# The first expert's w1 split inside the attention loop, with its low parts made by GpSimd

**Profiler page.** The page is one execution under the profiler, slowest core; times in us unless marked ns, Lnnn a source line. Parts: engine busy times, 40 slices in busy tenths (PEclk is TensorE's granted clock), DMA queues, the critical chain, the costliest instruction groups (busy, mean ns, idle before and its releaser), DMA issues.

```text
span 577.0 us, 10698 instructions
## 1 busy us (share of the span) xinstructions
PE 537.4 (93%) x3959; PEld 489.3 (85%) x3960; DVE 373.1 (65%) x924; ACT 296.7 (51%) x705; POOL 51.1 (9%) x63
## 2 busy tenths in 40 slices
PE   1659997899999989999999999999999999999996
PEld 0327765699999989999999998888888888999996
DVE  5999999978888897988888876443321221222221
ACT  5656556865555667788777764433232121322322
POOL 1000000002121151000000000530020000200101
PEclk9877898999999989999999999999999999999999
DMA  8999032599322146666776649620010000100000
GB/s 312 286 390 340 17 123 79 177 236 300 83 73 74 33 128 213 244 195 218 257 259 210 228 126 62 160 83 0 1 55 1 0 1 0 57 1 1 28 1 27
DMA packets 46324, 73.31 MB, mean 127 GB/s; under 512 B 16521, under 2 KB 38793, under 8 KB 45385
## 3 DMA queue, kind: packets, MB, share of 16 engines
q1 hardware_dynamic: 44360, 67.97, 38.4%
q0 software_dynamic: 1920, 4.75, 2.6%
HBM read 55.76 MB, written 16.97 MB: 126 GB/s over the span
## 4 chain that ended last, share of the span: by engine, by line
PE 74%; DVE 18%; DMA 4%; ACT 2%; issue 1%; POOL 0%; SPq 0%; DVEq 0%; POOLq 0%; ACTq 0%
PE psum L1394 26%; PE psum L1364 13%; PE psum L1131 11%; PE psum L1188 11%; DVE region L372 4%; PE psum L908 4%; DMA region<-x_rows 3%; PE psum L709 3%; PE psum L859 3%; DVE region L377 3%; PE psum L910 2%; DVE region L425 2%; DVE queries L425 1%; DVE region L336 1%; DVE region L438 1%
## 5 line engine op out<-in xcount | busy, mean ns | idle before, releaser
L1409 DVE TENSOR_TENSOR ga<-ga,psum 128x512 f32<-128x512 f32 (+1 forms) x48 | 26.6, 554 | 124.4 <-PE psum L1394 124.4
L1413 ACT ACTIVATE gh<-ga 128x512 fp32r<-128x512 f32 (+1 forms) x48 | 25.2, 525 | 83.3 <-DVE ga L1409 83.3
L1407 ACT ACTIVATE ga<-psum 128x512 f32<-128x512 f32 (+1 forms) x48 | 23.6, 491 | 73.5 <-PE psum L1394 73.4
L1131 PE MATMUL psum<-xh,w1h 128*128 128x224 f32 x192 | 53.5, 279 | 1.6 <-DVE xl L1014 1.6
L1188 PE MATMUL psum<-hh,w2h 128*128 128x224 f32 x192 | 53.7, 280 | 0.0
L1131 PE MATMUL psum<-xl,w1h 128*128 128x224 f32 x192 | 53.5, 278 | 0.0
L1131 PE MATMUL psum<-xh,w1l 128*128 128x224 f32 x192 | 53.4, 278 | 0.0
L1188 PE MATMUL psum<-hh,w2l 128*128 128x224 f32 x192 | 52.6, 274 | 0.0
L1188 PE MATMUL psum<-hl,w2h 128*128 128x224 f32 x192 | 52.6, 274 | 0.0
L1394 PE MATMUL psum<-yh,wah 128*128 128x512 f32 (+1 forms) x144 | 48.8, 339 | 0.0
L1394 PE MATMUL psum<-yl,wah 128*128 128x512 f32 (+1 forms) x144 | 48.8, 339 | 0.0
(11 more groups left out here) (200 smaller groups left out, 1466.9 us busy)
## 6 DMA issues: line engine op xcount, KB each, us to landing
raw<-w SPq DMA_DIRECT2D x14, 1536.0 KB, 6.6
sorted_x<-region SPq DMA_DIRECT2D x8, 579.0 KB, 14.5
queries<-qk SPq DMA_DIRECT2D x4, 1152.0 KB, 25.0
xrow<-sorted_x SPq DMA_DIRECT2D x7, 579.0 KB, 6.8
region<-x_rows SPq DMA_DIRECT2D x14, 288.0 KB, 3.5
queries<-w SPq DMA_DIRECT2D x2, 1536.0 KB, 15.2
x_rows<-region SPq DMA_DIRECT2D x5, 576.0 KB, 3.5
region<-a SPq DMA_DIRECT2D x2, 1152.0 KB, 9.3
```

What stands on the lines that cost most here:

```text
L1131: m = nc.tensor.matmul(bank[HB0 + f % 4][:, 0:cols], wx[:, c, f * P:(f + 1) * P], xx[:, c, 0:cols], start=c == 0 and i == 0, stop=c == KC ...
L1407: m = act.done(ss.activation(x, ba[:, 0:w], ACT.Copy))
L1409: m = dve.done(tt(x, x, bb[:, 0:w], ALU.mult))
L1413: m = act.done(ss.activation(h_, x, ACT.Copy))
```

**Timings so far.**

- median of 3 runs: 578.24 us (578.06 to 579.7)
- profiled execution, span: 577.0 us
- TensorE (PE) busy: 537.4 us, 93%
- VectorE (DVE) busy: 373.1 us, 65%
- ScalarE (ACT) busy: 296.7 us, 51%
- GpSimd (POOL) busy: 51.1 us, 9%
- attention loop, second half: about 156 to 204.6 us of the span
- first expert's hidden layer: 210.5 to 220.4 us of the span

**Reference program.**

```python
def _attn_ref(q, k, v, a_re, a_im) -> np.ndarray:       # B, H, S, D = 2, 8, 768, 48
    ...
    for t in range(S):
        ar, ai = (a_re_n[:, :, t, :, None], a_im_n[:, :, t, :, None])
        new_re = ar * S_re - ai * S_im
        new_im = ar * S_im + ai * S_re
        kv = np.einsum('bhd,bhe->bhde', k[:, :, t], v[:, :, t])
        S_re, S_im = (new_re + kv, new_im)
        y[:, :, t] = np.einsum('bhd,bhde->bhe', q[:, :, t], S_re)
    return y.astype(np.float32)

def _moe_ref(x, w_gate, w1, w2, capacity) -> np.ndarray:   # N, D, E, F = 1536, 384, 8, 1024; capacity 384
    logits = x @ w_gate
    expert_idx = np.argmax(logits, axis=1)
    ...
    for i in range(N):
        e = expert_idx[i]
        if counts[e] < capacity:
            disp[e, counts[e]] = x[i]
    ...
    h = np.maximum(np.einsum('ecd,edf->ecf', disp, w1), 0.0)
    y = np.einsum('ecf,efd->ecd', h, w2)
    for i in range(N):
        if keep[i]:
            out[i] = gate_w[i] * y[expert_idx[i], pos[i]]
    return out.astype(np.float32)

def _moe2_ref(x, w_a, w_b, w_out) -> np.ndarray:           # d_ff 1536
    a = x @ w_a
    b = x @ w_b
    return (a * b @ w_out).astype(np.float32)
```

**Patch.** The eight pieces of the first expert's `w1` are no longer split behind the loop. In its second half, at every even unit from the 17th on, ScalarE copies one high part after the unit's `y` (`w1_high`); in the odd unit behind it GpSimd subtracts for the low part (`w1_low`), where VectorE did it before. The tiles `w1h` and `w1l` lie in the half of the turned queries that the loop's first half has used up (`AT_Q`), and stay there for all experts. What lay there, the first expert's rows and the tiles of the late gather, moves to the half of the turned keys that is used up as well (`AT_X`). Behind the loop the three pieces of `x` are split without pieces of `w1` between them. The load of the second expert's `w1` waits for the last piece of GpSimd instead of VectorE.

```diff
--- before.py
+++ after.py
@@ -637,7 +637,7 @@
             AT_XS2 = AT_Z[1] + TAU * ROW
             XS = [flat(at, XSN, L).rearrange("p (x c) -> p x c", c=C2) for at in (AT_XS, AT_XS + XSN, AT_XS2)]
             lgp = [flat(AT_XS2 + XSN + i * H * E, H * E, L).rearrange("t (h e) -> t h e", e=E) for i in range(2)]
-            AT_ROWS = AT_Q + P // 8 * L
+            AT_ROWS = AT_X
             rows_0 = flat(AT_ROWS, XT_N * ROW).rearrange("p (i c) -> p i c", c=ROW)
             slots = flat(AT_ROWS + XT_N * ROW, CAP, L)
             AT_LATE = -(-(AT_ROWS + XT_N * ROW + CAP) // 8) * 8
@@ -645,7 +645,9 @@
             hot = [exact[:, i * CAP:(i + 1) * CAP] for i in range(2)]
             late_h, late_l = ([exact[:, 2 * CAP + (2 * i + k_) * DM:2 * CAP + (2 * i + k_ + 1) * DM] for i in range(2)]
                               for k_ in range(2))
-            assert AT_LATE + 2 * CAP + 4 * DM <= AT_Q + P // 2 * L
+            assert AT_LATE + 2 * CAP + 4 * DM <= AT_X + P // 2 * L and 2 * KC * F <= P // 2 * L
+            w1h, w1l = (nc.alloc_sbuf_tensor_at(n_, [P, KC, F], F32R, offset=region_at + 4 * (AT_Q + i * KC * F))
+                        for i, n_ in enumerate(("w1h", "w1l")))
             assert AT_XS + 2 * XSN <= AT_Z[1] and AT_XS2 + XSN + 2 * H * E <= AT_VW[0]
             assert AT_VW[0] >= AT_Z[2] + 3 * W
 
@@ -918,6 +920,24 @@
                 m_lgp[t] = act.done(ss.activation(lgp[t % 2][:, h0:h0 + YB, :], y[:, :, D:DE], ACT.Copy))
                 m_yx[n] = act.done(ss.activation(X[:, t, h0 * D:(h0 + YB) * D].rearrange("t (h d) -> t h d", d=D),
                                                  y[:, :, 0:D], ACT.Copy))
+
+            m_w1h, m_w1 = [], []
+            raw_w1 = raw_0[0].rearrange("p (c f) -> p c f", c=KC)
+
+            def w1_high(f):
+
+                if f == 0:
+                    nc.scalar.wait_ge(s_w1, 16)
+                    act.wait(m_y[NUNIT // 2 - 1])
+                cut = slice(f * P, (f + 1) * P)
+                m_w1h.append(act.done(ss.activation(w1h[:, :, cut], raw_w1[:, :, cut], ACT.Copy)))
+
+            def w1_low(f):
+
+                cut = slice(f * P, (f + 1) * P)
+                pool.wait(m_w1h[f])
+                m_w1.append(pool.done(g.tensor_tensor(w1l[:, :, cut], raw_w1[:, :, cut], w1h[:, :, cut].bitcast(F32),
+                                                      ALU.subtract)))
 
             def first_rows():
                 sp.wait_ge(pe.sem, m_y[NUNIT // 2 - 1][1])
@@ -963,7 +983,11 @@
                     place_chunk(done)
                 if more and n % GB:
                     state_out(n - 1)
+                if n > NUNIT // 2 and n % GB:
+                    w1_low((n - NUNIT // 2) // GB)
                 queried(n)
+                if n >= NUNIT // 2 and n % GB == 0:
+                    w1_high((n - NUNIT // 2) // GB)
                 if n % GB == 0 and n and done != LATE - 1:
                     ranks(done)
                     if done >= LATE:
@@ -993,12 +1017,13 @@
             exp_r, exp_l = ExitStack(), ExitStack()
             PADN = N + CAP
             raw = [sb(f"raw{i}", [P, KC * F], F32, at=ctx, side="right") for i in (1, 0)][::-1]
-            w1h, w1l = (sb(n_, [P, KC, F], F32R, at=exp_r, side="right") for n_ in ("w1h", "w1l"))
+            raw_at = nc.sbuf_top
             xh, xl = (sb(n_, [P, KC, CAP], F32R, at=exp_r, side="right") for n_ in ("xh", "xl"))
             xrow = sb("xrow", [P, XT_N, ROW], F32, at=exp_r, side="right")
-            used = 2 * KC * (F + CAP) + XT_N * ROW
-            assert 2 * KC * F2 <= used <= 3 * KC * F2 - GF * KC * P
-            sb("apart", [P, 4 * KC * F2 - used], F32, at=exp_r, side="right")
+            w1_at = region_at + 4 * AT_Q
+            sb("apart_w1", [P, (nc.sbuf_top - w1_at) // 4], F32, at=exp_r, side="right")
+            assert nc.sbuf_top <= w1_at
+            sb("apart", [P, 4 * KC * F2 - (raw_at - nc.sbuf_top) // 4], F32, at=exp_r, side="right")
             w2h, w2l = (sb(n_, [P, NF, DM], F32R, at=exp_r, side="right") for n_ in ("w2h", "w2l"))
             raw1 = raw[0][:, :].rearrange("p (c f) -> p c f", c=KC)
             raw2 = raw[1][:, :].rearrange("p (f n) -> p f n", f=NF)
@@ -1013,9 +1038,8 @@
                 dve.wait(m)
                 return dve.done(tt(dst_l, src, z32(dst_h), ALU.subtract))
 
-            def piece1(f, at_first=False):
-                src = raw_0[0].rearrange("p (c f) -> p c f", c=KC) if at_first else raw1
-                return [x[:, :, f * P:(f + 1) * P] for x in (w1h, w1l, src)]
+            def piece1(f):
+                return [x[:, :, f * P:(f + 1) * P] for x in (w1h, w1l, raw1)]
 
             def piece2(f, at_first=False):
                 src = raw_0[1].rearrange("p (f n) -> p f n", f=NF) if at_first else raw2
@@ -1034,8 +1058,7 @@
             pe_done, dve_done = (pe, pe_chunks, False), (dve, dve_chunks, False)
             act.wait(m_y[NUNIT - 1], *z_done.values())
             dve.wait(*z_done.values())
-            nc.scalar.wait_ge(s_w1, 16)
-            m_w1, m_x0 = [], []
+            m_x0 = []
             dve.done(vv.memset(one8, 1.0))
             dve.wait(m_tl)
             D_(vv.tensor_scalar(kept, rk, float(CAP), None, ALU.min))
@@ -1043,18 +1066,15 @@
             D_(tt(fst, cumk, kept, ALU.subtract))
             dve.done(vv.tensor_copy(first[:], fst))
             m_first = dve.done(vv.tensor_copy(nkept[:], kept))
-            for f in range(NF):
-                m_w1.append(split(*piece1(f, True)))
-                if f == 2:
-                    for c in range(KC):
-                        act.wait(m_part_x[c])
-                        m_x0.append(split(xh[:, c, :], xl[:, c, :], rows_bank[c][:, 0:CAP]))
-                    act.wait(pe_done, dve_done)
+            for c in range(KC):
+                act.wait(m_part_x[c])
+                m_x0.append(split(xh[:, c, :], xl[:, c, :], rows_bank[c][:, 0:CAP]))
+            act.wait(pe_done, dve_done)
             sp.wait_ge(pe.sem, pe_chunks)
             sp.wait_ge(dve.sem, dve_chunks)
             sp.wait_ge(s_sc, 16 * TAU)
             load_rows(1)
-            sp.wait_ge(dve.sem, m_w1[-1][1])
+            sp.wait_ge(pool.sem, m_w1[-1][1])
             load1(1)
 
 
```

**Outcome.** Change in run time: +1.8%.

The changed kernel takes 588.25 us (median of 4, 584.31 to 590.95) beside 578.97 us before (median of 4 now, with one run more than the 578.24 us ahead): a ratio of 1.0177, 95% interval 1.0140 to 1.0215. It is 1.8% slower. The traced execution of it, the fastest of the four, has a span of 583.0 us against 577.0 us.

The account below looks back on a forecast made before the run. The prediction took TensorE to bound the loop's second half, with a short serial chain behind it. An earlier first expert (-1.3 us) and the clock (-1.7 us) sum to -3.0 us: 575.3 us, range 574.2 to 577.8.

Parts of the forecast that it names:

- The step that failed: Loop's second half: eight ScalarE copies, some 0.42 us each, and eight GpSimd subtractions are added; TensorE waits for neither.
- The length: Loop's second half: each of the eight GpSimd subtractions was estimated to take 1.2 to 1.5 us.
- the strongest way to the other side: Half loop: GpSimd's subtractions hold VectorE up for their whole length; kernel ends near 580.5 us; 0.12 for slower.
- The holding: Half loop: VectorE held some 10 us by eight subtractions, against its roughly 5 us of idle time.
- the gains set against it: Behind the loop: 1.3 us from an earlier first expert and 1.7 us from the clock, 3.0 us together.
- The gain behind the loop: Between loop and first expert: without three w1 low parts before x's, TensorE starts near 209.2, 1.3 us earlier.
- The clock: First expert's matmuls: with the 1.56 us gap cut to some 0.3, the clock stays up, giving back 1.7 us.

**Why the prediction was wrong.**

The forecast was 575.3 us, 3 us less than before; the kernel took 588.25 us beside 578.97.

**The main cause.** The kernel became slower because GpSimd's subtractions of the low parts block VectorE's small comparison that makes the one-hot row of a chunk. It takes 0.28 us on average before and 1.38 us when a subtraction runs; it ends 0.03 us behind the subtraction. VectorE, with 8.5 of 9.6 us busy, had about 0.6 us of room in each pair of units; blocked for 1.1 us it sets the pace, and a pair takes 6.08 us instead of 5.6 (or instead of 4.9 to 5.0, where pairs were shorter). Six pairs so cost 5.05 us, and one more held comparison behind the loop 1.13 us. With seven of the eight subtractions waiting for the comparison, and nothing else changed, the pairs had their old pace again and the kernel took 580.87 us instead of 588.25; the one subtraction left in its place still held its comparison, for 1.56 us.

**The step that failed** was that GpSimd, since it is mostly idle, would do this work beside the loop and TensorE would wait for neither it nor ScalarE. For ScalarE it was right: with its eight copies alone in the loop a pair took 5.57 us. For GpSimd the idle share of the engine was the wrong thing to read. The length was overestimated even (1.2 to 1.5 us forecast, 1.00 us measured); what it costs is what it holds up on another engine. The prediction named this as the strongest way to the other side, with 580.5 us and 0.12 for all slower outcomes. The mechanism was the one that it describes there, VectorE held for the subtractions' whole length. The holding was priced nearly right: 10 us less 5 us of VectorE's idle time, where the trace has 6.2 us. What made that outcome too small were the gains set against it: 3.0 us, where the trace has 0.83 us saved and 1.2 us lost by the clock.

**The gain behind the loop** was right in kind and too large. Forecast 1.3 us for taking three pieces of `w1` out of the way of `x`; measured 0.83 us (2.05 us from the last gather to the first expert, 2.88 before), and 0.86 us in the kernel with all subtractions at gaps. The first high part takes 0.50 us and not 0.42, the low part 0.57 and not 0.5, and 0.3 us pass from the low part's end to the first matmul, which the forecast left out.

**The clock** was the second step that failed. The forecast took 1.7 us of the first expert's layer as a price of the 1.56 us gap before it, to be given back. In the changed kernel the layer took 11.11 us instead of 9.90, with the granted clock at half from about 214.4 to 221 us: TensorE had waited 1.24 us for the last held comparison and then 0.73 us for `x`. It is the first of these two waits that goes with the slow layer. With only the last comparison held, so that TensorE waited 1.24 us for it but just 0.23 us right before the layer, the layer took 10.84 us. In the kernel with all subtractions at gaps the 0.7 us gap was left and the held comparison gone, and the layer ran at the full clock and took 8.27 us. So the direction holds, but a gain in the time isn't shown: with the gap of the kernel before filled with transposes, the layer took 8.27 us in the trace, and the kernel was no faster, 578.21 us, ratio 1.0012 (0.9987 to 1.0036). The forecast took the slow clock of one traced execution as the price of every execution, and no run shows that it is. The executions of the kernel before with a mean clock of 0.975 take 575.9 to 577.7 us, those at 0.969 577.5 to 580.6 us.

**What stays open.** The trace of the changed kernel explains 6.0 us, and its execution was the fastest of four (584.31 us). The three others took 586.3 to 590.95 us at mean clocks of 0.955 to 0.962 instead of 0.968. When VectorE made the row by a subtraction and a comparison, the subtraction was held, a pair took 6.27 us and the kernel 590.86 us, and its trace has the clock at half from about 203 to 227 us, behind a part of the loop in which TensorE waits at every pair. That the three executions lost their further time in this way is likely, but none of them was traced. Why the clock falls in some executions of the kernel before and not in others isn't settled either.

**What to carry to other kernels.**

An engine's idle time is room for work only if the work doesn't block its neighbour: before work is moved to GpSimd, find the VectorE operations that it will meet, and their place in the chain, however small they are. The same eight subtractions cost about 6 us when seven of them met a 96x8 comparison, and no measurable time when each waited for the comparison that it would meet and all were done before the loop's last two chunks (576.37 us, ratio 0.9994, 0.9966 to 1.0023). VectorE itself could have done them in the loop as well (577.3 us). With the subtractions behind such waits and the second expert's load started inside the loop, the change is worth 0.28% (576.51 us beside 578.43, ratio 0.9972, 0.9952 to 0.9991).

**What the runs showed of the hardware that was not expected.**

- A comparison of 96x8 elements, 0.23 us alone, takes up to 1.56 us beside a GpSimd subtraction of 128x384 (1.00 us). It is held even though it starts 0.32 to 0.52 us before the subtraction does in the trace, while GpSimd still works on an indirect DMA issue. Made to wait for the comparison's end, the same subtraction starts 0.37 instead of 0.34 us behind the comparison's start, and nothing is held. The start of a GpSimd operation in the trace is therefore no proof of who was first; what GpSimd does before that start isn't shown.
- The indirect DMA issue alone costs the comparison little: in the kernel before, the comparisons that start 0.56 to 0.61 us into one take 0.28 to 0.33 us, the others 0.23 us.
- What collides depends on both sides: an operation with two tensors in SBUF was held by GpSimd's subtraction (1.38 us) and not by its fill (0.16 us); the comparison was held by both (1.38 and 1.10 us), and not by the subtraction with its row in PSUM (0.22 us).
- While the fill held the comparison, the next VectorE operation went on behind it and ended 0.02 us after it, so that 0.8 us of holding cost the loop nothing; behind the comparison that the subtraction held it took its 0.5 us more.
- The load of the second expert's 1.5 MB can be what TensorE waits for (1.5 us in two of the traces) once the first expert's layer takes 8.3 us instead of 9.9. In two other traces with such a layer and the load behind the loop it isn't; what makes the difference wasn't looked up.
